# Filter tables in shorter runs, a second buffer set for the first batch, zero stores on another queue, and a new order of gathers and scatters

**Profiler page.** How to read it: one execution, slowest core, us unless ns; L and a number is a source line. 1 busy time by engine, 2 the same in 40 slices (tenths; PEclk the granted TensorE clock), 3 DMA queues, 4 the chain that set the end, 5 groups by cost and what they waited for, 6 DMA issues and landing times. The chain is left out here.

```text
span 631.1 us, 8778 instructions
## 1 busy us (share of the span) xinstructions
PE 536.8 (85%) x3444; PEld 432.4 (69%) x3444; DVE 221.2 (35%) x333; ACT 214.0 (34%) x384; POOL 199.4 (32%) x180
## 2 busy tenths in 40 slices
PE   5346739899998999798488679999999999999992
PEld 2123314336665566566388678999999999999992
DVE  6014102323233645281568026422433344322210
ACT  2201213244331333245242126443453454443320
POOL 0050010000000000004711774677557855765121
PEclk9759677899996999779589979999999999999997
DMA  8799999697644773499962123196316913291000
GB/s 299 237 234 246 337 287 296 188 327 236 205 137 128 241 227 117 147 306 383 391 242 68 50 68 101 63 383 231 109 42 230 384 52 114 76 390 61 26 27 29
DMA packets 62641, 121.67 MB, mean 193 GB/s; under 512 B 7568, under 2 KB 34944, under 8 KB 62208
## 3 DMA queue, kind: packets, MB, share of 16 engines
q1 hardware_dynamic: 32752, 56.86, 27.3%
q10 hardware_dynamic: 21056, 38.44, 18.4%
q0 software_dynamic: 8784, 25.73, 13.3%
HBM read 61.19 MB, written 59.81 MB: 192 GB/s over the span
## 5 line engine op out<-in xcount | busy, mean ns | idle before, releaser
L547 DVE TENSOR_TENSOR pq<-wide,fab 96x1024 f32<-96x1024 f32 x48 | 58.6, 1220 | 170.7 <-PE wide L324 170.7
L970 PE MATMUL bank<-w2h,hh 128*128 128x256 f32 x384 | 110.9, 289 | 8.4 <-ACT o_out L763 8.4
L970 PE MATMUL bank<-w2l,hh 128*128 128x256 f32 x384 | 109.7, 286 | 0.0
L970 PE MATMUL bank<-w2h,hl 128*128 128x256 f32 x384 | 109.7, 286 | 0.0
L801 DVE SCALAR_TENSOR_TENSOR hl<-wide,hh 128x384 fp32r<-128x384 f32 x64 | 35.0, 556 | 131.4 <-ACT hh L755 131.4
L970 PEld LDWEIGHTS bank<-w2h,hh 128*128 128x128 f32 x384 | 74.7, 194 | 8.7 <-ACT o_out L763 8.7
L324 PE MATMUL wide<-z_in,wf 64*128 64x256 f32 (+1 forms) x384 | 61.8, 446 | 20.5 <-DMA z_in<-t_scratch 13.5
L885 POOL DMA_INDIRECT out<-o_out,token x48 | 49.3, 1027 | 84.2 <-ACT o_out L763 72.6
L970 PEld LDWEIGHTS bank<-w2l,hh 128*128 128x128 f32 x384 | 74.7, 195 | 0.0
L970 PEld LDWEIGHTS bank<-w2h,hl 128*128 128x128 f32 x384 | 74.7, 194 | 0.0
L324 PEld LDWEIGHTS wide<-z_in,wf 64*128 64x128 f32 (+1 forms) x384 | 36.7, 205 | 46.2 <-issue 19.0
(11 more groups left out here) (90 smaller groups left out, 873.6 us busy)
## 6 DMA issues: line engine op xcount, KB each, us to landing
w_raw<-in_w SPq DMA_DIRECT2D x16, 1024.0 KB, 8.7
out<-zero SPq DMA_DIRECT2D x15, 1024.0 KB, 14.8
t_scratch<-t_out ACTq DMA_DIRECT2D x36, 256.0 KB, 5.5
z_in<-t_scratch SPq DMA_DIRECT2D x48, 192.0 KB, 4.6
u_scratch<-v_out ACTq DMA_DIRECT2D x48, 192.0 KB, 3.9
v_in<-u_scratch SPq DMA_DIRECT2D x36, 256.0 KB, 5.2
y_rows<-y ACTq DMA_DIRECT2D x18, 512.0 KB, 4.8
out<-zero ACTq DMA_DIRECT2D x9, 1024.0 KB, 14.2
```

What stands on the lines that cost most here:

```text
L547: nc.vector.tensor_tensor(pq[0:QR, h % 2], wide[0:QR], fab[0:QR, 2 * h:2 * h + 2].rearrange("r k a d -> r a k d"), ALU.mult).then_inc(m_do ...
L970: mm = nc.tensor.matmul(ps[4 + (b * ST + s) % 2][:, 0:D], hx[:, b % 2, f, s * P:(s + 1) * P], wt[:, k, f, :], start=(f == 0 and m == 0), s ...
```

**Starting point.**

| what | value |
|---|---|
| median time of 3 runs | 629.59 us |
| profiled execution: its time, its span | 633.31 us, 631.1 us |
| PE busy | 536.8 us (85%) |
| DVE, ACT, POOL busy | 221.2, 214.0, 199.4 us |
| windows 20:30 / 30:40 / 50:60: DMA share, GB/s | 0.70, 239 / 0.94, 228 / 1.02, 238 |
| windows 60:80 / 80:110: DMA share, GB/s | 1.03, 327 / 0.95, 288 |
| window 280:300: DMA share, GB/s | 0.96, 357 |
| windows 400:500 and 500:600: PE busy, granted clock | 100.00 us each, 1.00 |
| granted TensorE clock in the slice of about 300 to 316 us / 363 to 379 us, tenths of full speed | 5 / 7 |
| gate gather (`o_gate`), from issue to landing, median | 4.3 us |

**Task.**

```python
batch, seq, dim = (8, 3072, 256);  E, F = 8, 1024;  cap = 768
X = np.fft.rfft(x, axis=1)
y = np.fft.irfft(X * (filt_r + 1j * filt_i)[None, :, :], n=x.shape[1], axis=1)
x = y.reshape(B * S, D)
logits = x @ w_gate
expert_idx = np.argmax(logits, axis=1)
gate_w = softmax(logits)[np.arange(N), expert_idx]
# the first cap tokens of each expert are kept, in order of the tokens
for i in range(N):
    e = expert_idx[i]
    if counts[e] < capacity:
        disp[e, counts[e]] = x[i]; pos[i] = counts[e]; counts[e] += 1; keep[i] = True
h = np.maximum(np.einsum('ecd,edf->ecf', disp, w1), 0.0)
y = np.einsum('ecf,efd->ecd', h, w2)
out[i] = gate_w[i] * y[expert_idx[i], pos[i]]      # kept tokens; all other rows are zero
```

**Modification.** Four things are changed. `in_fab` is laid out in memory as 16 blocks of 96 x 1024, so that a table load reads and writes runs of 4 KB where it had 16 KB. In the first batch the chunks 3 to 5 are copied into the idle tile `v_in` in place of `t_out`, without a wait for earlier stores, and the five loads of constants move from before the first stage to behind it on ScalarE's queue. The nine first zero stores move from ScalarE's queue, between the steps of the last batch, to SP's queue behind the weight loads. On GpSimd the order "gather 2, gather 3, scatter 0, gather 4, scatter 1" becomes "gather 2, scatter 0, gather 3, scatter 1, gather 4", and the low part of w2 of the pair's first expert is made before the gather of block b + 3 and the scatter of block b (b = 2, 6, 10), where it stood behind that scatter.

```diff
--- before.py
+++ after.py
@@ -250,7 +250,8 @@
                           wf_d[:, pr]).then_inc(tables[g], 16)
             eng.dma_start(wbi[0:QR].rearrange("r (a p) c -> r a p c", a=2)[:, :, pr],
                           wbi_d.rearrange("r (a p) c -> r a p c", a=2)[:, :, pr]).then_inc(tables[g], 16)
-            eng.dma_start(fab[0:QR, pr], fab_d[:, pr]).then_inc(tables[g], 16)
+            eng.dma_start(fab[0:QR, pr].rearrange("r (h k) a d -> r h (k a d)", k=2),
+                          fab_d[4 * g:4 * g + 4].rearrange("h r c -> r h c")).then_inc(tables[g], 16)
 
         def x_load(eng, t, c):
 
@@ -307,6 +308,11 @@
                 v_load(sp, t, c)
             raw_load(sp, r, 1, 0)
             raw_load(sp, r, 1, 1)
+            if r == 0:
+                sp.wait_ge(set_up, 1)
+                sp.nop(nofuse=True)
+                for k in range(FIRST_ZEROS):
+                    sp.dma_start(out_z[k], zero_view).then_inc(first_zeroed, 16)
 
         def pe_forward(pe, t, r, h):
             n, g = t * NH + h, t * NG + h // 2
@@ -446,16 +452,17 @@
         def act_a(act, t, i):
             c, h = divmod(i, 2)
             n = t * 2 + c // 3
-            if h == 0 and n > 0:
+            buf = v_in if t == 0 and c >= 3 else t_out
+            if h == 0 and t > 0:
                 act.wait_ge(t_written[c % 3], n * 32)
             act.wait_ge(a_done, t * 12 + i + 1)
-            nc.scalar.copy(t_out[:, c % 3, 2 * h:2 * h + 2, :],
+            nc.scalar.copy(buf[:, c % 3, 2 * h:2 * h + 2, :],
                            ps[i % 2][:, :].rearrange("p (n d) -> p n d", d=D)).then_inc(t_evac, 1)
             if h == 1:
                 act.wait_ge(t_evac, t * 12 + i + 1)
                 for a in range(2):
                     dst = zt[t, a].rearrange("(n r) (p d) -> (r p) n d", r=2, d=D)
-                    act.dma_start(dst[:, c * CH:(c + 1) * CH, :], t_out[a:P:2, c % 3]).then_inc(t_written[c % 3], 16)
+                    act.dma_start(dst[:, c * CH:(c + 1) * CH, :], buf[a:P:2, c % 3]).then_inc(t_written[c % 3], 16)
 
         def act_back(act, t, h):
             g, half = divmod(h, 2)
@@ -530,8 +537,6 @@
                     act_split(act, r, 0, 1, t + 1)
                 if i == 10:
                     act_split(act, r, 1, 0, t + 1)
-                if r == 0 and i >= 5:
-                    act.dma_start(out_z[i - 5], zero_view).then_inc(first_zeroed, 16)
 
         def dve_stage(dve, t, r, rt, after_another):
             if after_another:
@@ -582,6 +587,7 @@
             if n > 0 or t > 0:
                 dve.wait_ge(route_step, t * ROUTE_STEPS + n)
             if n == 0:
+                dve.wait_ge(consts, 16 * 5)
                 dve.wait_ge(lg_done, t * 12 + 12)
                 ins = nc.vector.tensor_copy(raw, ps[7][:, 0:E * N2])
             elif n == 1:
@@ -909,24 +915,26 @@
                 low_split(pool, r, 1, 1)
 
         def pool_experts(pool, r, last):
-            for b in range(BLOCKS):
+            if r == 0:
+                pool.wait_ge(tokens_set, 6)
+                rows_ready(pool, last)
+            pool_gather(pool, r, 2)
+            pool.wait_ge(first_zeroed, 16 * FIRST_ZEROS)
+            if r > 0:
+                pool.wait_ge(rest_zeroed, 16 * LATE_ZEROS)
+            pool_sent(pool, r, 0)
+            pool_gather(pool, r, 3)
+            pool_sent(pool, r, 1)
+            pool_gather(pool, r, 4)
+            for b in range(2, BLOCKS):
                 q, i = divmod(b, 4)
-                if b == 0 and r == 0:
-                    pool.wait_ge(tokens_set, 6)
-                    rows_ready(pool, last)
-                if b + 2 < BLOCKS:
-                    pool_gather(pool, r, b + 2)
-                if b == 0:
-                    pool.wait_ge(first_zeroed, 16 * FIRST_ZEROS)
-                    if r > 0:
-                        pool.wait_ge(rest_zeroed, 16 * LATE_ZEROS)
-                if b > 0:
-                    pool_sent(pool, r, b - 1)
-                if i == 0 and q > 0:
-                    low_split(pool, r, 2 * q + 1, 1)
+                if i == 2 and q < E // 2 - 1:
+                    low_split(pool, r, 2 * q + 2, 1)
+                if b + 3 < BLOCKS:
+                    pool_gather(pool, r, b + 3)
+                pool_sent(pool, r, b)
                 if i == 3 and q < E // 2 - 1:
-                    low_split(pool, r, 2 * q + 2, 1)
-            pool_sent(pool, r, BLOCKS - 1)
+                    low_split(pool, r, 2 * q + 3, 1)
 
         def pe_experts(pe, r, last):
             def turn(b):
@@ -1066,13 +1074,17 @@
                 for i in range(12):
                     act_a(act, first, i)
                 if r == 0:
-                    act.dma_start(sq[:, :, :], sq_d).then_inc(consts, 16)
-                    act.dma_start(wai[:, :], wai_d).then_inc(consts, 16)
-                    act.dma_start(wgs[:, :, :], wg.rearrange("(h p) e -> p h e", p=P)).then_inc(consts, 16)
-                    act.dma_start(rows[:, :, :], row_d).then_inc(consts, 16)
-                    act.dma_start(nums[:, :], num_d).then_inc(consts, 16)
                     act.wait_ge(set_up, 3)
-                stages(first, last, lambda t, a, a_from, ai, rt: act_stage(act, t, a, a_from, ai, rt))
+
+                def stage(t, a, a_from, ai, rt):
+                    act_stage(act, t, a, a_from, ai, rt)
+                    if t == 0:
+                        act.dma_start(sq[:, :, :], sq_d).then_inc(consts, 16)
+                        act.dma_start(wai[:, :], wai_d).then_inc(consts, 16)
+                        act.dma_start(wgs[:, :, :], wg.rearrange("(h p) e -> p h e", p=P)).then_inc(consts, 16)
+                        act.dma_start(rows[:, :, :], row_d).then_inc(consts, 16)
+                        act.dma_start(nums[:, :], num_d).then_inc(consts, 16)
+                stages(first, last, stage)
                 act_last(act, last - 1, r)
                 act_exp(act, last - 1)
                 act_experts(act, r)
@@ -1097,7 +1109,6 @@
             nc.vector.memset(o_gate[:, :, :].rearrange("p b s -> p (b s)"), 0.0).then_inc(set_up, 1)
             nc.vector.memset(wbi[QR:P].rearrange("p u c -> p (u c)"), 0.0).then_inc(set_up, 1)
             dve.wait_ge(set_up, 7)
-            dve.wait_ge(consts, 16 * 5)
 
             def run(r, first, last):
                 stages(first, last, lambda t, a, a_from, ai, rt: dve_stage(dve, t, r, rt, t > first + 2))
@@ -1164,7 +1175,7 @@
                                token // P + 1, token % P], 1).astype(_np.float32)
     arrays = {
         "in_x": _np.ascontiguousarray(inputs["x"]).reshape(B, N1, N2, D),
-        "in_fab": _np.concatenate([fr[re_order], fi[im_order]]),
+        "in_fab": _np.ascontiguousarray(_np.concatenate([fr[re_order], fi[im_order]]).reshape(QR, NH, 4 * D).transpose(1, 0, 2)),
         "in_wg": _np.ascontiguousarray(inputs["moe_w_gate"]),
         "in_w1": _np.ascontiguousarray(inputs["moe_w1"]), "in_w2": _np.ascontiguousarray(inputs["moe_w2"]),
         "in_wa": wa, "in_wf": wf, "in_wbi": wbi, "in_wai": wai, "in_sq": squares, "in_rows": per, "in_nums": numbers,
```

**After the run.** Slower: a run takes 2.6% more time than it did.

The changed kernel takes 647.07 us (median of 10 runs, 643.27 to 648.88); the kernel before took 630.64 us in the same session (10 runs, 626.01 to 633.33). The ratio is 1.026, 95% interval 1.023 to 1.029: 16 us slower. The profiled execution after has a span of 648.5 us against 631.1 us.

The account below looks back on a forecast made before the run. TensorE was taken to bound the expert phase, and the DMA engines the start until about 110 us. Loss 41 us less gains 24 us gives 17 us on 629.6: 646 us, range 630 to 660.

Parts of the forecast that it names:

- a loss of 41 us: Expert phase, blocks 5, 9 and 13: TensorE stalls behind the low split of w2, 3 x 13.7 = 41 us.
- gains of 24 us: Sum of 8 us at the start, 9 us at the end of the last batch, 7 us from scatter 0.
- the forecast had about 10: Block 5's gate rows land at 417.7 us, TensorE is ready just before 408.4: about 10 us stall, likewise blocks 9, 13.
- The forecast had 4 us for each: After each stall at blocks 5, 9 and 13: TensorE's clock at 7 tenths for a slice, costing near 4 us.
- start and first batch, forecast 8: Start: DMA idle 3 us, about 2.5 us for constants' bytes, some more from shorter runs letting small stores through: 8 us.
- zero stores, forecast 9: End of last batch: ScalarE no longer held 9.0 us issuing two zero stores; with the clock drop there, 9 us gained.
- scatter 0 ahead of gather 3, forecast 7: Block 1: scatter 0 goes 7.8 us earlier, removing a 7.4 us wait and most of TensorE's 8.4 us idle: 7 us.
- The strongest counter-case: First stage: without 16 KB runs DMA reaches 327 GB/s, saving some 20 us; 618 us total; faster by over 1%: 0.1.

**Why the prediction was right.**

The change was forecast to make the kernel 17 us slower, at 646 us (630 to 660): a loss of 41 us in the expert phase against gains of 24 us. The kernel took 647.07 us against 630.64 us, ratio 1.026 (1.023 to 1.029).

**The main cause: an in-order queue with the wrong head.** Float32 weights are split into a high part, made by ScalarE, and a low part. On GpSimd the making of w2's low part for the next pair's first expert was placed ahead of the gather of the block that TensorE needs next. It waits for ScalarE's high part, which can't be written before the old weights are used up; the gather needs none of that. In the changed kernel GpSimd stood idle for 13.3 us at this point and TensorE then waited 11.4 us for the gathered gates of block 5, 10.8 us at block 9 and 11.2 us at block 13. With the split alone put back behind the scatter the changed kernel took 608.6 us, 0.974 (0.967 to 0.981) of the kernel before, and none of the three waits was left (two short ones of 2.4 us together stayed). With that move alone, made in the kernel before, it took 665.1 us, 1.063 (1.053 to 1.074) of it, and the three waits were there (32.3 us). This is shown in both directions. From the ratios of the two ways the move costs 33 us (1.026 less 0.974, of 628 us; 28 to 38) and 40 us (0.063 of 628; 33 to 46). The traces bound it better: from the conversion of block 4 to the end of the span it is 238.9 to 240.3 us in the six kernels without the move and 277.7 and 279.7 us in the two with it, so the move costs 37 to 41 us.

**The size of the loss: 41 us forecast, 39.4 us in the trace, by two errors that nearly cancel.** Block 4 is converted 22.0 us earlier than before (390.8 to 368.8) and the span ends 17.4 us later, so 39.4 us are lost behind block 4. The waits are 33.4 us of it, 11.1 us each; the forecast had about 10, since it took the landing of the last gate transfer from a median of 4.3 us, while here TensorE resumed 6.0 us after that transfer was issued at 391.5. The other 6 us, 2 us for each wait, is mostly the clock: after the wait matmuls start 0.21 us apart in place of 0.12, until 402.1 us, and the granted clock is 0.50, that is 1.2 GHz, from 397.6 to 402.0 us, and 1.00 from 402.2 us on; in the kernel before it was 1.00 throughout 396 to 404 us. The forecast had 4 us for each, from the mean clock of one slice of 15.8 us (7 tenths), which gives no end of the slow stretch. The spacing of the matmuls gives it, here behind the 8.4 us wait of the kernel before:

```profile
370.12 0.42 PE L970 MATMUL bank<-w2h,hh 128*128 128x256 f32 x1
370.34 0.42 PE L970 MATMUL bank<-w2l,hh 128*128 128x256 f32 x1
...
370.75 0.28 PE L970 MATMUL bank<-w2h,hh 128*128 128x256 f32 x1
370.87 0.28 PE L970 MATMUL bank<-w2l,hh 128*128 128x256 f32 x1
```

The slow spacing lasts from 366.1 to about 370.7 us, so 4.6 us went by at little more than half the pace, and about 2 us were lost there too, where the forecast counted 4. The Trainium skill, on the page TensorE: Matmul & The Clock Gate, section "HAM oscillation — how this bites in real kernels", describes the same pattern: waits for DMA between groups of matmuls put TensorE back to its lower clock. The trace agrees: after 11.4 us of idle TensorE ran 4.6 us at the 1.2 GHz pace.

**The gains: 24 us forecast, 16 to 22 us measured.** Comparing the two traces, the raw weights of the experts are asked for 5.3 us earlier (start and first batch, forecast 8), the tokens of the last batch are ready another 8.1 us earlier (zero stores, forecast 9), and block 4 another 8.6 us earlier (scatter 0 ahead of gather 3, forecast 7), 22.0 us in all. Timed alone, the parts give 2.8 us for the 4 KB runs (ratio 0.996, 0.992 to 0.999), 2.1 us for buffers and constants (0.997, 0.993 to 1.001), 5.3 us for the zero stores (0.992, 0.987 to 0.996) and 7.3 us for the order (0.988, 0.985 to 0.992), 17.5 us in all, and the changed kernel without the harmful move gains 16.4 us (12 to 21). So the gains were sized too high, by some 2 us by the traces and by 7 us by the times, in the start (5 us for 8) and in the zero stores (5 for 9).

A pair of traces is weak evidence for the start: the same code, in four kernels that don't change this stretch, asked for the raw weights at 259.6 to 270.3 us. The two later stretches are firmer. From there to the conversion of block 0 it is 44.1 to 46.4 us with the stores on ScalarE's queue (five kernels) and 37.7 to 39.0 us without (three). From block 0 to block 4 it is 76.4 to 78.6 us in the old order (five) and 69.3 to 69.5 us in the new (three).

For the zero stores the forecast also looked at the wrong place. It took its 9 us from the 9.0 us in which ScalarE issues the last two of them, and from the drop of the clock there. With the stores moved alone, ScalarE waits 6.4 us for VectorE at that point, where it had been idle for 8.5 us, so only some 2 us were to be had there. The rest is gained before it: the copies of the last batch end 30.9 us after the request for the raw weights, where they ended after 37.7 us. That fits the 0.6 to 2.7 us for which each of the seven earlier stores had held ScalarE between those copies; the seven were not moved by themselves.

**How much is luck.** The order of events, the three waits and the sign were forecast from the rows and came true. That 17 us forecast meets 16.4 us measured to within 1 us is closer than any of its terms is known: waits and clock were off in opposite directions, and the loss lies between 33 and 41 us and the gains between 16 and 22 us, depending on whether ratios or traces are read.

**The strongest counter-case** was that 16 KB runs hold the DMA engines at 240 GB/s in the first stage and that 4 KB runs would save some 20 us. It doesn't hold. With 4 KB runs the changed kernel moves 234 and 226 GB/s in the windows 30 to 40 and 40 to 50 us at a DMA share of 1.02 and 1.03 (228 and 242 before), and the first filter table lands after 15.5 us, where it was 14.9. Alone the shorter runs leave 240 and 238 GB/s in these windows and are worth 3 us. The early start of the first filter step came from buffers and constants: 32.9 us with these alone, 39.5 with the shorter runs alone, 39.0 before.

**What to carry to other kernels.**

On an engine that issues in order, ask of each instruction not only when its result is needed but when its last input can exist, and what stands behind it: work that waits for a late producer belongs behind the transfers that the bottleneck engine waits for. A wait is attributed by the profile to the last thing that arrived (here a small gate transfer, "DMA o_gate"); the cause was one queue up, in the idle time of the engine that issued it. Several good parts can hide behind one bad one: undo each part alone before a change is dropped. Here two of the four other parts gain 5 and 7 us, the two at the start 2 to 3 us each at the edge of what the runs resolve, and the sum with the fifth is slower. And compare a stretch over several traces before a few us of it are put down to a change: the same code asked for the raw weights at 259.6 to 270.3 us.

**What the runs showed of the hardware.**

Two things were not expected. After 11.4 us of idle the slow stretch of TensorE cost only about 2 us, half of what a coarse slice of the clock suggested. And the length of the runs from 4 to 16 KB hardly mattered to a load into 96 partitions: 15.5 and 14.9 us for the same 1.5 MB, and 15.3 us with only the runs made shorter.

A gate gather shows 0.99 us on GpSimd at 391.50, but TensorE got its data only at 397.51. The Trainium skill says why on the page Perfetto Trace Analysis, section "DMA Instruction — SWDGE (GPSIMD)": the interval ends when the descriptors are written, not when the data has moved. The trace agrees: about 5 of the 6.0 us lie outside the bar.
